# Turning x2 token-major for the theta phase: from TensorE transposes to 16-bit DMA transposes

## What was changed

The transposes of `theta(n)` are gone. GpSimd copies the 128 tokens of a tile into `halves`, all lower 16 bits apart from all upper ones (`split_halves`); one DMA on SyncE's queue transposes these 128 x 1024 16-bit elements into `halves_t`; GpSimd puts the halves together again as float32 in `x2_tok` (`join_halves`), which `z32` reads instead of PSUM. `halves` and `halves_t` are single buffers. Tiles 0 to 5 are turned ahead of the tok_r loads; tiles 6, 7 and 8 stand between the pieces of tok_r and tok_i on SyncE's and GpSimd's queues, tiles 9 to 11 behind the last piece of tok_i. On VectorE the residual of the last channel chunk (`x2_out(NC_ - 1)`) moves ahead of the fifth tile's angle reduction. The scratch for dynamic DMA is set to 2048.

```diff
--- before.py
+++ after.py
@@ -16,6 +16,7 @@
 F32 = mybir.dt.float32
 F32R = mybir.dt.float32r
 BF16 = mybir.dt.bfloat16
+U16 = mybir.dt.uint16
 ALU = mybir.AluOpType
 ACT = mybir.ActivationFunctionType
 AX = mybir.AxisListType
@@ -58,6 +59,9 @@
         one = sb(ctx, "one", [P, 1], F32)
         scale = sb(ctx, "scale", [P, 1], F32)
         stage = sb(ctx, "stage", [P, 2, 1536], F32)
+        x2_tok = sb(ctx, "x2_tok", [P, NT, DM], F32)
+        halves = sb(ctx, "halves", [P, 2, DT, P], U16)
+        halves_t = sb(ctx, "halves_t", [P, 2 * DT, P], U16)
         with ExitStack() as ax:
             x_early = sb(ax, "x_early", [P, EARLY, 2, 4 * P], F32R)
         with ExitStack() as a0:
@@ -195,6 +199,9 @@
         s_x2 = sem("s_x2")
         s_x2_hi = sem("s_x2_hi")
         s_x2_s = sem("s_x2_s")
+        s_halves = sem("s_halves")
+        s_halves_t = sem("s_halves_t")
+        s_x2_tok = sem("s_x2_tok")
         s_th_pe = sem("s_th_pe")
         s_ang = sem("s_ang")
         s_theta = sem("s_theta")
@@ -336,7 +343,25 @@
             load_v(NP - 1, 1)
             load_weights(W_CH1[2])
 
-            for n in range(W_CH1[3], len(chunks)):
+            def token_major(n):
+                sp.wait_ge(s_halves, n + 1)
+                if n:
+                    sp.wait_ge(s_x2_tok, n)
+                sp.dma_start_transpose(halves_t[:], halves[:].rearrange("p h d n -> p (h d n)")
+                                       ).then_inc(s_halves_t, 16)
+
+            for n in range(W_CH1[3], W_R[0]):
+                load_weights(n)
+            for n in range(NT):
+                token_major(n)
+            for n in range(W_R[0], W_I[1]):
+                load_weights(n)
+            for i, n in enumerate(W_I[1:3]):
+                token_major(NT + i)
+                load_weights(n)
+            for n in range(NT + 2, B * NT):
+                token_major(n)
+            for n in W_CH:
                 load_weights(n)
 
             with sp.Fori(0, NC_ * DT) as i:
@@ -445,11 +470,43 @@
             for n in W_CH2:
                 weights_lo(pool, n)
 
+            def split_halves(n):
+                chunk, i = n // HT, n % HT
+                pool.wait_ge(s_x2, DT * (chunk + 1))
+                if n:
+                    pool.wait_ge(s_halves_t, 16 * n)
+                pool.tensor_copy(halves[:], act_u[:, chunk * CH:(chunk + 1) * CH].bitcast(U16).rearrange(
+                    "p (d n h) -> p h d n", d=DT, h=2)[:, :, :, i * P:(i + 1) * P]).then_inc(s_halves, 1)
+
+            def join_halves(n):
+                pool.wait_ge(s_halves_t, 16 * (n + 1))
+                if n >= NT:
+                    pool.wait_ge(s_z32, n - NT + 1)
+                pool.tensor_copy(x2_tok[:, n % NT, :].bitcast(U16).rearrange("p (c h) -> p h c", h=2),
+                                 halves_t[:].rearrange("p (h d) c -> p h (d c)", h=2)).then_inc(s_x2_tok, 1)
+
+            def token_major(chunk):
+                for n in range(HT * chunk, HT * chunk + HT):
+                    split_halves(n)
+                    if n > HT * chunk:
+                        join_halves(n - 1)
+                join_halves(HT * chunk + HT - 1)
+
+            token_major(0)
+            token_major(1)
             weights_lo(pool, W_TH[0])
             weights_lo(pool, W_R[0])
+            split_halves(NT)
             weights_lo(pool, W_R[2])
-            for n in W_I:
+            join_halves(NT)
+            split_halves(NT + 1)
+            weights_lo(pool, W_I[0])
+            join_halves(NT + 1)
+            split_halves(NT + 2)
+            join_halves(NT + 2)
+            for n in W_I[1:3]:
                 weights_lo(pool, n)
+            token_major(3)
             pool.wait_ge(s_z, B * NT)
             for n in W_CH:
                 split_weights(n)
@@ -769,13 +826,6 @@
 
             def theta(n):
 
-                chunk, i = n // HT, n % HT
-                pe.wait_ge(s_x2, DT * (chunk + 1))
-                if n >= 2:
-                    pe.wait_ge(s_z32, n - 1)
-                for d in range(DT):
-                    mm = pe.transpose(ps[:, 2 + n % 2, d * P:(d + 1) * P],
-                                      act_u[:, chunk * CH + d * HS + i * P:][:, 0:P], ident[:])
                 pe.wait_ge(s_x2_s, n + 1)
                 if n == 0:
                     arrived(pe, W_TH)
@@ -798,10 +848,8 @@
                     if t == 0 and c == 1:
                         pe.wait_ge(s_u2, d + 1)
                     if t == 0 and c == 2:
-                        if d in (0, 3):
-                            pe.wait_ge(s_z32, B * NT - 1 if d == 0 else B * NT)
-                        if d == 2:
-                            pe.wait_ge(s_theta, B * NT)
+                        if d in (0, 2):
+                            pe.wait_ge(s_theta, B * NT - 1 if d == 0 else B * NT)
                     if t == 0 and c == 3:
                         pe.wait_ge(s_u2, DT + d + 1)
                     for f, w in enumerate((tok_r_s, tok_i_s)):
@@ -1365,8 +1413,9 @@
 
             def z32(n):
                 dve.wait_ge(s_cos, n + 1)
+                dve.wait_ge(s_x2_tok, n + 1)
                 dve.tensor_tensor(wave[:, n % 2, 0:2, :], wave[:, n % 2, 0:2, :],
-                                  ps[:, 2 + n % 2, :].unsqueeze(1).broadcast_to([P, 2, DM]),
+                                  x2_tok[:, n % NT, :].unsqueeze(1).broadcast_to([P, 2, DM]),
                                   ALU.mult).then_inc(s_z32, 1)
 
             def z_lo(n):
@@ -1380,11 +1429,11 @@
                     add_in_place(c, d, Y_BANK[c][d]).then_inc(s_u2, 1)
 
             for n in range(B * NT):
+                if n == NT - 2:
+                    x2_out(NC_ - 1)
                 reduce_angle(n)
                 if n and n != NT:
                     z_lo(n - 1)
-                if n == NT - 2:
-                    x2_out(NC_ - 1)
                 if 1 <= n < B * NT - 2:
                     x2_lo(n + 2)
                 z32(n)
@@ -1435,7 +1484,7 @@
         "tok_i": rows(inputs["moe2_w_tok_i"].T), "ch": rows(inputs["moe2_w_ch"]),
     }
     arrays = {f"{n}_dram": np.ascontiguousarray(a) for n, a in arrays.items()}
-    nc = bacc.Bacc("TRN2", target_bir_lowering=False, num_devices=1)
+    nc = bacc.Bacc("TRN2", target_bir_lowering=False, num_devices=1, dynamic_dma_scratch_size=2048)
     args = [nc.dram_tensor(n, a.shape, F32, kind="ExternalInput").ap() for n, a in arrays.items()]
     out = nc.dram_tensor("out_dram", (NC_ * DT, P, HS), F32, kind="ExternalOutput").ap()
     clustered_mixer(nc, *args, out)
```

## What the kernel has to compute

```python
theta = x @ w_theta                      # x is x2, [2, 768, 512]
zr, zi = x * np.cos(theta), x * np.sin(theta)
y = np.einsum('ts,bsd->btd', w_tok_r, zr) + np.einsum('ts,bsd->btd', w_tok_i, zi)
u = x + y
return u + np.maximum(u @ w_ch, 0.0)
```

## Baseline

| | |
|---|---|
| time, median of 3 (lowest to highest) | 655.33 us (655.17 to 656.29) |
| profiled execution: time / span | 654.07 us / 652.0 us |
| TensorE matmul busy (PE) | 645.7 us, 99% |
| weight load (PEld) | 574.7 us, 88% |
| VectorE (DVE) / ScalarE (ACT) / GpSimd (POOL) | 341.4 (52%) / 291.5 (45%) / 157.7 us (24%) |
| chain that ended last | PE 98%, DVE 1% |
| mean granted TensorE clock | 0.997 of full |

### One profiled run, no edit

The page is one execution under the profiler, slowest core; times in us unless marked ns, Lnnn a source line. Parts: engine busy times, 40 slices in busy tenths (PEclk is TensorE's granted clock), DMA queues, the critical chain, the costliest instruction groups (busy, mean ns, idle before and its releaser), DMA issues.

```text
span 652.0 us, 10729 instructions
## 1 busy us (share of the span) xinstructions
PE 645.7 (99%) x3962; PEld 574.7 (88%) x3962; DVE 341.4 (52%) x562; ACT 291.5 (45%) x527; POOL 157.7 (24%) x91
## 2 busy tenths in 40 slices
PE   8999999999999999999999999999999999999998
PEld 7767777777677769999999999999999999999997
DVE  6778888787877845432033033132588156551142
ACT  6767677777777744443022013012686045510010
POOL 5573405133166533053000002001324000070000
PEclk8999999999999999999999999999999999999999
DMA  6496565745457401031000000100321000000022
GB/s 221 100 225 167 145 154 115 175 87 157 106 136 148 145 24 49 0 98 65 1 0 1 1 0 1 48 1 24 125 95 65 0 1 1 0 1 1 2 97 98
DMA packets 18127, 46.91 MB, mean 72 GB/s; under 512 B 3152, under 2 KB 7248, under 8 KB 18096
## 3 DMA queue, kind: packets, MB, share of 16 engines
q1 hardware_dynamic: 18096, 46.48, 26.2%
HBM read 24.15 MB, written 3.15 MB: 42 GB/s over the span
## 4 chain that ended last, share of the span: by engine, by line
PE 98%; DVE 1%; ACT 0%; issue 0%; POOL 0%; POOLq 0%
PE ps L462 20%; PE ps L464 20%; PE ps L463 20%; PE ps L519 10%; PE ps L537 10%; PE ps L507 6%; PE ps L508 5%; PE ps L545 1%; PE ps L777 1%; PE ps L695 1%; PE ps L483 1%; PE ps L498 1%; PE ps L471 1%; PE ps L634 0%; PE ps L491 0%; DVE neg_max L1186 0%
## 5 line engine op out<-in xcount | busy, mean ns | idle before, releaser
L885 ACT ACTIVATE prob<-ps,neg_max 128x768 f32<-128x768 f32 x96 | 86.4, 900 | 34.9 <-DVE neg_max L1186 34.8
L1186 DVE TENSOR_REDUCE neg_max<-ps 128x1 f32<-128x768 f32 x96 | 90.4, 949 | 12.6 <-PE ps L508 11.7
L1008 ACT ACTIVATE g_s<-ps 128x384 fp32r<-128x384 f32 x48 | 23.6, 492 | 139.4 <-PE ps L464 139.4
L464 PE MATMUL ps<-u_s,ch_s 128*128 128x384 f32 (+1 forms) x256 | 85.5, 334 | 0.0
L462 PE MATMUL ps<-u_s,ch_s 128*128 128x384 f32 (+1 forms) x256 | 85.5, 334 | 0.0
L463 PE MATMUL ps<-u_s,ch_s 128*128 128x384 f32 (+1 forms) x256 | 85.5, 334 | 0.0
L519 PE MATMUL ps<-ident,prob 128*128 128x128 f32 x576 | 84.0, 275 | 0.2 <-DVE pt L1196 0.2
L519 PEld LDWEIGHTS ps<-ident,prob 128*128 128x128 f32 x576 | 67.9, 141 | 15.7 <-ACT prob L885 6.0
L507 PE MATMUL ps<-ka,qa 128*128 128x384 f32 x192 | 73.7, 384 | 0.5 <-ACT prob L885 0.2
L1324 DVE TENSOR_TENSOR act_u<-ps,act_u 128x384 f32<-128x384 f32 (+1 forms) x32 | 16.9, 555 | 99.8 <-PE ps L464 99.8
L538 PE MATMUL ps<-pt,v_s 128*64 128x384 f32 x192 | 68.8, 494 | 0.0
(11 more groups left out here) (162 smaller groups left out, 1302.1 us busy)
## 6 DMA issues: line engine op xcount, KB each, us to landing
stage<-ch_dram SPq DMA_DIRECT2D x9, 768.0 KB, 4.5
qa<-pair_s SPq DMA_DIRECT2D x30, 192.0 KB, 3.0
ka<-pair_s SPq DMA_DIRECT2D x30, 192.0 KB, 4.0
raw<-q_dram SPq DMA_DIRECT2D x8, 384.0 KB, 3.2
raw<-k_dram SPq DMA_DIRECT2D x8, 384.0 KB, 4.7
v_s<-v_dram SPq DMA_DIRECT2D x16, 192.0 KB, 2.4
out_dram<-act_u SPq DMA_DIRECT2D x16, 192.0 KB, 1.9
qb<-pair_s SPq DMA_DIRECT2D x15, 192.0 KB, 3.4
```

What stands on the lines that cost most here:

```text
L464: return pe.matmul(o, a_hi, b_hi, start=False, stop=stop)
L885: act.activation(prob[:, s % 2, :].rearrange("p (c k) -> p c k", c=2), ps[:, 2 * (s % 2):2 * (s % 2) + 2, 0:HS], ACT.Exp, bias=neg_max[:, ...
L1186: dve.tensor_reduce(neg_max[:, s % 12:s % 12 + 1], ps[:, slot:slot + 2, 0:HS], AX.XY, ALU.max, negate=True).then_inc(s_max, 1)
```

## Expected

TensorE was taken to bound the kernel in the theta phase. Twelve groups of transposes at 0.44 us, 5.3 us, came off 655.3 us, with the additions beside TensorE and no wait; forecast 650.2 us, range 649.2 to 659.

## Timing with the edit

New time over old: 0.9942, so faster.

The change makes the kernel faster by 0.6%: 652.39 us (median of 5, 650.45 to 652.61) against 655.39 us (median of 5, 655.17 to 656.29), ratio 0.9942 with a 95% interval of [0.9926, 0.9958]. The profiled execution took 652.61 us, span 650.5 us. For the kernel before it is 649.00 - 456.44 = 192.6 us, or 192.9 us with the first group of transposes, which starts 0.35 us earlier; after the change it is 647.52 - 458.34 = 189.2 us. The phase is 3.7 us shorter.

A forecast was written before the change was run, and what follows sets the result against it.

The forecast's parts named there:

- The price of the transposes: Theta phase on TensorE: a group of four transposes costs 0.44 us, twelve groups 5.3 us, all on the path.
- The other lengths that the prediction took for TensorE: Theta matmuls usually 0.23 us apart; about 3 us for batch 0's last theta tile; then 48 matmuls at 0.17 us.
- VectorE stays in its slack: VectorE's chain: the earlier residual costs it some 2 us, well inside its slack.
- nothing waits: Second piece of tok_i: GpSimd has it split by about 496 us, and it is wanted near 504.
- The price of the transfer: Transposing transfer beside TensorE: estimated at 5 us, a little over the 4.2 us of a plain weight load.
- The way to 663 us: Transfers of say 15 us split tok_i's second piece near 517, 13 us late; chance "not small", slower overall 0.27.
- The moved residual: On VectorE's chain: the earlier residual costs some 2 us, inside the slack.

## Review

### Why the prediction was right, and what it missed

In this part "the phase" is the stretch from the start of the first theta matmul to the start of VectorE's last instruction, and "the low part of x2" (`x_s`) is what VectorE makes for each tile and the theta matmuls read.

The main cause of the outcome is TensorE work taken off a phase in which TensorE never paused, less a new wait. Without the 48 transposes and with nothing in their place the phase is 5.3 us shorter. The whole change makes it 3.7 us shorter, because GpSimd's copies hold up VectorE and TensorE then waits 1.4 us for one low part of x2. The forecast was 650.2 us, 5.2 us under before; measured were 652.39 us, 3.0 us under before by the medians and 3.8 us by the ratio. The direction and its reason were right. That the range, 649.2 to 659 us, covers the 2.2 us by which the forecast was too low is partly luck: its upper part was there for slow transfers, and these did not come.

- **The price of the transposes was right.** The prediction took them at 0.44 us for a group of four, read from the distance of the starts, and twelve groups at 5.3 us. By their rows, 48 times 272 ns, it would have been 13 us. With the transposes gone and nothing in their place the phase, counted before from the first transposes, fell from 192.9 to 187.6 us: 5.3 us. (Taken off 655.3 us this gives 650.0; why the forecast says 650.2 is not told.) The other lengths that the prediction took for TensorE stand in the trace of before: theta matmuls start 0.23 us apart (456.76, 456.99, 457.22), the last theta tile of batch 0 takes 2.9 us (493.40 to 496.25), and the mixing matmuls start 0.17 us apart (30 of them from 498.18 to 503.38).
- **That VectorE stays in its slack was wrong, and this is the step that failed.** The prediction said that nothing waits. It looked only at whether GpSimd delivers its own results in time (the second piece of the weights tok_i), and not at what GpSimd's copies do to its neighbour. Beside a copy VectorE's clamp of the angle took 1.45 us instead of 0.43 and the low part of z 2.04 us instead of 1.22, twice over; the fifth tile's low part of x2 came 3.3 us later. Of these TensorE had 1.9 us of slack: with nothing added it began the fifth tile at 485.27 us, and the low part had ended at 483.40. So it waited 1.4 us. With the copies alone and no transfers it waited 1.2 us; with the same 24 copies, those of tiles 6 to 8 moved behind the last piece of tok_i (22 to 42 us later), it didn't wait and the phase was 187.6 us again.
- **The gain ate part of the slack itself.** Before, the fifth tile had 3.9 us, between the end of its low part and its first theta matmul:

```profile
481.42 0.68 DVE L1334 TENSOR_TENSOR x_s<-act_u,x_s 128x512 fp32r<-128x512 f32 x1
...
486.01 0.48 PE L462 MATMUL ps<-theta_s,x_s 128*128 128x512 f32 x1
```

TensorE, 0.44 us a tile faster, gave up about 2 us of them. In a kernel that has the copies and keeps TensorE's transposes too, no wait for the low part appeared, only 0.45 us for a PSUM bank, and the phase was 0.6 us longer than before.

- **The contention stands in the trace of before.** There, too, VectorE's second angle product (L1362, two operands in SBUF) takes 1.6 to 2.2 us beside GpSimd's low parts, and 0.69 us away from them:

```profile
468.06 3.51 POOL L264 TENSOR_TENSOR tok_r_s<-stage,tok_r_s 128x1536 fp32r<-128x1536 f32 x1 [9.97 <-ACT tok_r_s L850]
...
469.88 2.23 DVE L1362 SCALAR_TENSOR_TENSOR turn<-turn 128x512 f32<-128x512 f32 x1
...
484.21 0.69 DVE L1362 SCALAR_TENSOR_TENSOR turn<-turn 128x512 f32<-128x512 f32 x1
```

The four of these products that start beside a low part end 0.54 to 0.56 us after it, whatever their length: at 472.11, 479.91, 492.75 and 500.74, the low parts at 471.57, 479.36, 492.20 and 500.18. After the change it is alike with the copies: the clamp ends 0.28 us after the copy in which it starts, the low part of z 1.07 us after, each a little less than its undisturbed 0.43 and 1.22 us. Two kinds of rows with one operand in PSUM were as long beside GpSimd as without it: before, the first angle product takes 0.68 us inside a low part (497.86; the low part runs from 496.53 to 500.18) and 0.69 us away from one (483.49), and in the kernel with both the copies and the transposes the product that reads x2 from PSUM takes 1.21 us beside a copy (508.65; the copy runs from 508.15 to 509.63) and 1.22 us without one. Where it reads x2 from SBUF, it takes 2.05 us beside a copy in the kernel with the copies alone (511.01; the copy runs from 510.52 to 511.99). What holds up these rows, the runs don't show.

- **The price of the transfer was an overestimate that did no harm.** Estimated at 5 us, a transposing transfer of 128 x 1024 16-bit elements landed in 3.1 us (median; one took 7.6), and the copies, taken at 2 us by an estimate that names no row, took 1.0 to 1.8 us. The way to 663 us, transfers of 15 us, was not there. With the transfers the phase was 0.2 us longer than with the copies alone, by one execution of each; the transfers by themselves were not measured. Nor were the transposing transfers slow beside plain ones in the same trace: plain ones of 192 KB landed in 1.9 to 4.0 us (medians of six kinds), two of 256 KB in 2.8 and 4.8 us, and the transposing ones, of 256 KB too, in 3.1 us.
- **The moved residual was misjudged.** The prediction booked the earlier residual of the last channel chunk as a cost of 2 us inside VectorE's slack; its four rows took 1.94 us, before as after. In the kernel with the copies alone, putting it back made TensorE wait 3.1 us for it at the start of the mixing, and the phase 3.5 us longer, 192.5 us against the 192.9 of before. The move is thus a condition of the gain: with the copies and without the move nearly all of it was gone.
- **The rest is the start of the run.** In the two profiled executions the first theta matmul comes at 456.44 us before and 458.34 us after, although the first instruction that the change adds stands at 330 us: 2.2 us of difference exist already at 16 us (and before, 0.35 us of transposes precede that matmul). That is why the two profiled spans differ by 1.5 us only, where the phase differs by 3.7.

What stays open: whether the changed kernel itself, its transfers included, gains the 1.4 us when the copies of tiles 6 to 8 are moved behind the last piece of tok_i, as the kernel without transfers does; and what the transfers cost without the copies.

### What to carry to other kernels

Price work taken off a pipelined TensorE by the distance of the starts around it, not by the durations of its rows: here 0.44 us a group, not four times 272 ns. When work moves to GpSimd, ask not only whether GpSimd has time, but which VectorE instructions stand beside it: here those with two SBUF operands, and the clamp with one, took longer beside its copies (2.05 instead of 1.22 us, 1.47 instead of 0.43), which is up to 1.9 us for a pair of copies, about the 1.9 us of slack that the chain had. Put such copies where the neighbour's chain has slack, and do first on the delayed engine what the critical one wants next.

### What the runs showed of the hardware

The first 16 us set up to 2.2 us of the time. The start of TensorE in the kernel before (first fence) and after the change (second), the same work:

```profile
3.37 2.64 PE L634 MATMUL ps<-identb 128*128 128x128 bf16 x28
6.55 3.40 PE L471 MATMUL ps<-cen_t,raw 128*128 128x32 f32 x24 [0.53 <-DVE cen_t L1128]
```

```profile
3.42 3.19 PE L691 MATMUL ps<-identb 128*128 128x128 bf16 x28
6.59 5.33 PE L528 MATMUL ps<-cen_t,raw 128*128 128x32 f32 x24
```

The 24 small matmuls took 3.40 and 5.33 us. The granted clock in the record of before is 0.50 of full from 8.7 to 12.1 us, with TensorE busy since 6.55 us. That of after shows no such fall, and yet the ten matmuls behind the 24 take 1.25 us there, as they do before at a recorded clock of 0.50; in the kernel with copies and transposes they take 0.72 us at a recorded clock of 1.00. So the record of after seems to lack a slow stretch; nothing here shows how long it was. It has nothing to do with the change: with nothing added the 24 took 3.17 us and the granted clock was 0.50 from 9.0 to 15.8 us, with the copies alone they took 5.33 us, and spans of the kernel before on one chip ran from 652.1 to 654.1 us. Any comparison of single executions closer than 2 us has to start behind this stretch.
